# Experts 1 to 3: the first product in 2x2x2 blocks with seven products in place of eight

### What does this kernel compute?

```python
def _moe_ref(x, domain_probs, w1, w2):      # x: 3072 x 384, out of the attention
    N, D = x.shape
    E = w1.shape[0]                         # 4 experts; w1: 4 x 384 x 1024, w2: 4 x 1024 x 384
    p = domain_probs / (domain_probs.sum(-1, keepdims=True) + 1e-09)
    out = np.zeros((N, D), dtype=np.float32)
    for e in range(E):
        h = np.maximum(x @ w1[e], 0.0)
        out += p[:, e:e + 1] * (h @ w2[e])
    return out.astype(np.float32)

def reference(q, k, v, beta, ...):
    x = attention(q, k, v, beta)            # delta rule, 4 x 8 heads, 768 steps, 48 wide
    x = _moe_ref(x, ...)
    return _moe2_ref(x, ...)                # gated layer, 384 -> 1536 -> 384
```

### What does the change do?

Expert 0 keeps its form. For experts 1 to 3 the work is cut into 36 groups, each of two feature tiles by two chunks of 512 tokens (three pairs of chunks, four pairs of feature tiles, three experts). In a group, the two first row tiles of the weights (A11, A12, A22 and the sums S1 to S4) and of x (B11, B21, B22 and the sums T1 to T4) are multiplied in the Winograd form of Strassen's scheme with seven products; the third row tile (A13, A23 by B31, B32) is added with four plain products. Shared partial results are copied between PSUM banks by ScalarE (BA to BB, BA to BC, BC to BD), one goes through SBUF (BE to p5), and VectorE adds it to two banks. The second product is cut into eight pieces of six matmuls; those of a group are issued between the products of the group behind it, over three banks.

The sums of x are made by GpSimd during expert 0, split by ScalarE and VectorE, and stored to HBM; the blocks come from there and from x through twelve slots. The split weights have one set of buffers (before: two), and are renewed for the next expert pair by pair behind the group that used them last; the four sums of the weights are made by GpSimd. The raw second weights are loaded in halves. The loops of these parts are unrolled. In the diff, removed lines are left out (they stand in the kernel above), as are semaphore declarations and expert 0's own code where it only has new names.

```diff
--- before.py
+++ after.py
...
+def experts(nc, x_hi, x_lo, xc, w1, w2, early, acc, w1raw, w2raw, w1_in, room, x_first, x_first_in, ahead):
     E, D, F = w1.shape
     N = x_hi.shape[1]
     KD, KF, NCK = D // P, F // P, N // T
+    NS, NJ = NCK // 2, KF // 2
+    NG = (E - 1) * NS * NJ
     ctx = ExitStack()
     with ctx:
...
         bank = [ctx.enter_context(nc.psum_tensor(f"ebank{n}", [P, 512], F32)) for n in range(8)]
...
+        BA, BB, BC, BD, BE = bank[:5]
+        obank = bank[5:]
+        KH, pn = early.kh, early.weights
         NHB = 4
...
+        xpool = sb("xpool", [P, 9 * 2 * T], F32R)
+        hpool = sb("hpool", [P, 2, 4, 2, T], F32R)
+        wc = [sb(f"wc{part}", [P, NJ, 9, P], F32R) for part in "hl"]
+        w2s = [sb(f"w2s{part}", [P, KF, D], F32R) for part in "hl"]
+        tb = sb("tb", [P, 4, T])
+        p5 = tb[:, 0, :]
+        sums = sb("sums", [P, 4, P])
+        W = KD * T
+        xs = [x_first, [xpool[:, W * i:W * (i + 1)].rearrange("p (t n) -> p t n", n=T) for i in range(2)]]
+        w1half = [xpool[:, W * i:W * (i + 1)].rearrange("p (t f) -> p t f", f=KH * P) for i in (2, 3)]
+        w2half = [xpool[:, W * i:W * (i + 1)].rearrange("p (t d) -> p t d", d=D) for i in (4, 5)]
+        hs = [[hpool[:, 1, i, part, :] for part in range(2)] for i in range(NHB)]
+        th, tl = (hpool[:, 0, :, part, :] for part in range(2))
+        NSLOT = 12
+        def place(at, part):
+            at %= NSLOT
+            t = room if at < 3 else xpool
+            at = 2 * (at % 3 if at < 3 else at - 3) + part
+            return t[:, T * at:T * (at + 1)]
+        B11, T1, T2, B21, B31, T3, B22, B32, T4 = range(9)
+        A11, A12, A13, A22, A23, S1, S2, S3, S4 = range(9)
+        DIRECT = {B11: (0, 0), B21: (1, 0), B31: (2, 0), B22: (1, 1), B32: (2, 1)}
+        SUMMED = {T1: 0, T3: 1, T2: 2, T4: 3}
...
         x_in = [x_first_in, sem("x_in1")]
...
+        def which(g):
+            return 1 + g // (NS * NJ), g // NJ % NS, g % NJ
+        def renewed(g):
+            e, s, j = which(g)
+            return (e + 1, j) if s == NS - 1 and e + 1 < E else None
+        def direct(raw, j):
+            f = 2 * P * j
+            return (raw[:, 0:3, f:f + P], slice(A11, A13 + 1)), (raw[:, 1:3, f + P:f + 2 * P], slice(A22, A23 + 1))
...
             def _(sp):
...
+                def load_w1(e):
                     sp.dma_start(w1raw[:, :, :], w1[e].rearrange("(t p) f -> p t f", p=P)).then_inc(w1_in, 16)
...
+                def load_w2(e, half):
+                    past(sp, w2_lo, NJ * (e - 1) + NJ // 2 * half)
+                    rows = slice(F // 2 * half, F // 2 * (half + 1))
+                    sp.dma_start(w2raw[:, :, :], w2[e, rows].rearrange("(t p) d -> p t d", p=P)).then_inc(w2_in, 16)
...
+                def load_block(at):
+                    s, n = at // 9 % NS, at % 9
+                    if at >= NSLOT:
+                        g = NJ * ((at - NSLOT) // 9) + NJ
+                        sp.wait_ge({B11: p1_rdy, T1: p5_rdy, T2: u2_rdy, B21: c11_rdy, B31: c21_rdy, T3: u3_rdy,
+                                    B22: c12_rdy, B32: c22_rdy, T4: c21_rdy}[(at - NSLOT) % 9], g)
+                    if n in SUMMED and at < 9 * NS:
+                        sp.wait_ge(xc_out[s], 32)
+                    for part in range(2):
+                        if n in DIRECT:
+                            kt, half = DIRECT[n]
+                            src = (x_hi, x_lo)[part][P * kt:P * (kt + 1),
+                                                     2 * T * s + T * half:2 * T * s + T * (half + 1)]
+                        else:
+                            src = xc[part][s, :, SUMMED[n], :]
+                        sp.dma_start(place(at, part).bitcast(F32), src).then_inc(xb_in[at % NSLOT], 16)
                 for c in range(NCK):
                     sp.dma_start(acc[:, TT * c:TT * (c + 1), :], early.part[T * c:T * (c + 1), :]
                                  .rearrange("(t p) d -> p t d", p=P)).then_inc(acc_in[c > 0], 16)
                     if c == 0:
                         load_x(1, 1)
...
+                        load_w2(1, 0)
+                sp.wait_ge(first1, KH)
+                sp.wait_ge(first2, KH)
+                load_w1(1)
+                for c in range(NCK):
+                    if c + 2 < NCK:
+                        sp.wait_ge(h_rdy, KH * (c + 1))
+                        sp.wait_ge(xb_done, 4 * (c // 2) + 4)
+                        load_x(c + 2, c % 2)
+                    if c == 2:
+                        load_w2(1, 1)
+                    if c % 2:
+                        s = c // 2
+                        sp.wait_ge(tl_done, 4 * (s + 1))
+                        for part, src in enumerate((th, tl)):
+                            sp.dma_start(xc[part][s].bitcast(F32), src.bitcast(F32)).then_inc(xc_out[s], 16)
+                sp.wait_ge(w1_lo, NJ)
+                load_w1(2)
+                load_w2(2, 0)
+                sp.wait_ge(h_rdy, KH * (NCK - 1))
+                for at in range(3):
+                    load_block(at)
+                sp.wait_ge(h_rdy, KH * NCK)
+                for at in range(3, 9):
+                    load_block(at)
+                sp.wait_ge(o_used, KH * NCK)
+                for at in range(9, NSLOT):
+                    load_block(at)
+                at = NSLOT
+                for g in range(NG):
+                    while at < 9 * NG // NJ and (at - NSLOT) // 9 * NJ + NJ - 1 <= g:
+                        load_block(at)
+                        at += 1
+                    if renewed(g) and which(g)[2] == NJ // 2:
+                        load_w2(renewed(g)[0], 1)
+                    if g % (NS * NJ) == NS * NJ - 1 and 1 + g // (NS * NJ) < E - 1:
+                        e = 1 + g // (NS * NJ)
+                        sp.wait_ge(w1_lo, NJ * (e + 1))
+                        if e + 2 < E:
+                            load_w1(e + 2)
+                        else:
+                            ahead(sp)
+                        if e + 2 < E:
+                            load_w2(e + 2, 0)
             @block.gpsimd
             def _(pool):
...
+                def totals(s):
+                    for cp in range(2):
+                        pool.wait_ge(x_in[cp], 32 * (s + 1))
+                    past(pool, tl_done, 4 * s)
+                    for i, (cp, kt) in enumerate(((0, 0), (1, 0), (1, 1), (0, 1))):
+                        nc.gpsimd.tensor_tensor(tb[:, i, :], xs[cp][0][:, kt, :].bitcast(F32),
+                                                xs[cp][1][:, kt, :].bitcast(F32), ALU.add).then_inc(xb_done, 1)
+                    pool.wait_ge(xb_done, 4 * (s + 1))
+                    b11, b12, b22, b21 = (tb[:, i, :] for i in range(4))
+                    nc.gpsimd.tensor_tensor(b11, b12, b11, ALU.subtract).then_inc(t_done, 1)
+                    nc.gpsimd.tensor_tensor(b12, b22, b12, ALU.subtract).then_inc(t_done, 1)
+                    pool.wait_ge(t_done, 4 * s + 2)
+                    nc.gpsimd.tensor_tensor(b22, b22, b11, ALU.subtract).then_inc(t_done, 1)
+                    pool.wait_ge(t_done, 4 * s + 3)
+                    nc.gpsimd.tensor_tensor(b21, b21, b22, ALU.subtract).then_inc(t_done, 1)
+                def renew(e, j):
+                    k = NJ * (e - 1) + j
+                    pool.wait_ge(w1_in, 16 * e)
...
+                    nc.gpsimd.tensor_tensor(s1, a21, a22, ALU.add).then_inc(sums_done, 1)
+                    nc.gpsimd.tensor_tensor(s3, a11, a21, ALU.subtract).then_inc(sums_done, 1)
+                    pool.wait_ge(sums_done, 4 * k + 1)
+                    nc.gpsimd.tensor_tensor(s2, s1, a11, ALU.subtract).then_inc(sums_done, 1)
+                    pool.wait_ge(sums_done, 4 * k + 3)
+                    nc.gpsimd.tensor_tensor(s4, a12, s2, ALU.subtract).then_inc(sums_done, 1)
+                    pool.wait_ge(w1_hi, k + 1)
+                    pool.wait_ge(sums_done, 4 * k + 4)
+                    for raw, at in (*direct(w1raw, j), (sums[:, :, :], slice(S1, S4 + 1))):
+                        last = nc.gpsimd.tensor_tensor(wc[1][:, j, at, :], raw, wc[0][:, j, at, :].bitcast(F32),
+                                                       ALU.subtract)
+                    last.then_inc(w1_lo, 1)
+                    pool.wait_ge(w2_hi, k + 1)
+                    for f in (2 * j, 2 * j + 1):
+                        last = nc.gpsimd.tensor_tensor(w2s[1][:, f, :], w2raw[:, f % (KF // 2), :], w2s[0][:, f, :].bitcast(F32),
+                                                       ALU.subtract)
+                    last.then_inc(w2_lo, 1)
+                totals(0)
+                renew(1, 0)
+                renew(1, 1)
+                totals(1)
+                renew(1, 2)
+                renew(1, 3)
+                totals(2)
+                for e in range(2, E):
+                    for j in range(NJ):
+                        renew(e, j)
             @block.scalar
...
```

(204 more changed lines are left out.)

153 lines of the change are left out of this document (63 added, 90 removed).

### What did one profiled run look like?

How to read it: one execution, slowest core, us unless ns; L and a number is a source line. 1 busy time by engine, 2 the same in 40 slices (tenths; PEclk the granted TensorE clock), 3 DMA queues, 4 the chain that set the end, 5 groups by cost and what they waited for, 6 DMA issues and landing times. The chain is left out here.

```text
span 1652.6 us, 37312 instructions
## 1 busy us (share of the span) xinstructions
PE 1592.8 (96%) x15782; PEld 1419.3 (86%) x15782; DVE 651.6 (39%) x1173; ACT 431.1 (26%) x852; POOL 275.8 (17%) x404
## 2 busy tenths in 40 slices
PE   4899999999989999999999999999899999999999
PEld 3688888888879999999999989999788888888887
DVE  5777887888533222222222222222343222222222
ACT  3344344443323112111221111111243222222222
POOL 4644544555201103000030000000000000000000
PEclk9899999999999999999999999999999999999999
DMA  6334444543265241112211121110030000000000
GB/s 133 74 83 133 109 111 92 127 111 77 80 237 203 76 153 39 39 38 77 113 39 39 59 84 39 39 42 35 29 115 20 1 19 1 19 0 19 0 20 19
DMA packets 171740, 113.37 MB, mean 69 GB/s; under 512 B 82224, under 2 KB 151216, under 8 KB 171600
## 3 DMA queue, kind: packets, MB, share of 16 engines
q1 hardware_dynamic: 171600, 111.33, 22.9%
HBM read 92.43 MB, written 18.87 MB: 67 GB/s over the span
## 5 line engine op out<-in xcount | busy, mean ns | idle before, releaser
L1181 DVE SCALAR_TENSOR_TENSOR hl<-ebank,hh 128x512 fp32r<-128x512 f32 x168 | 116.3, 692 | 497.3 <-ACT hh L1144 497.3
L1144 ACT ACTIVATE hh<-ebank 128x512 fp32r<-128x512 f32 x168 | 100.7, 599 | 577.6 <-PE ebank L1212 577.6
L1212 PE MATMUL ebank<-w2h,hh 128*128 128x384 f32 x672 | 226.3, 337 | 0.0
L1210 PE MATMUL ebank<-w2l,hh 128*128 128x384 f32 x672 | 226.2, 337 | 0.0
L1211 PE MATMUL ebank<-w2h,hl 128*128 128x384 f32 x672 | 225.5, 336 | 0.0
L1210 PEld LDWEIGHTS ebank<-w2l,hh 128*128 128x128 f32 x672 | 126.2, 188 | 7.2 <-issue 0.6
L1406 DVE TENSOR_TENSOR prod<-gbank,gate 128x512 f32<-128x512 f32 x72 | 49.7, 690 | 208.4 <-ACT gate L1353 208.4
L1211 PEld LDWEIGHTS ebank<-w2h,hl 128*128 128x128 f32 x672 | 126.2, 188 | 5.9
L1212 PEld LDWEIGHTS ebank<-w2h,hh 128*128 128x128 f32 x672 | 126.1, 188 | 0.0
L1331 POOL COPY stage<-acc 128x1536 f32 (+1 forms) x5 | 7.4, 1473 | 600.8 <-POOLq L1070 323.5
L1210 PE MATMUL ebank<-room,w1h 128*128 128x512 f32 x252 | 98.8, 392 | 4.3 <-DVE w1l L1168 4.3
(11 more groups left out here) (173 smaller groups left out, 3229.1 us busy)
## 6 DMA issues: line engine op xcount, KB each, us to landing
room<-x_hi SPq DMA_DIRECT2D x12, 768.0 KB, 4.3
room<-x_lo SPq DMA_DIRECT2D x12, 768.0 KB, 5.8
xh<-x_hi SPq DMA_DIRECT2D x12, 768.0 KB, 4.3
xl<-x_lo SPq DMA_DIRECT2D x12, 768.0 KB, 5.8
brep<-in_beta SPq DMA_DIRECT2D x24, 256.0 KB, 5.8
k_raw<-in_k SPq DMA_DIRECT2D x12, 384.0 KB, 4.6
v_raw<-in_v SPq DMA_DIRECT2D x12, 384.0 KB, 6.1
q<-in_q SPq DMA_DIRECT2D x12, 384.0 KB, 6.4
```

Source lines behind the costliest of these rows:

```text
L1144: nc.scalar.activation(hs[i][0][:, :], bank[i][:, :], ACT.Relu).then_inc(hh_done, 1)
L1181: nc.vector.scalar_tensor_tensor(out=hs[i][1][:, :], in0=bank[i][:, :], scalar=0.0, in1=hs[i][0][:, :].bitcast(F32), op0=ALU.max, op1=ALU. ...
L1210: mm(dst, stat[0], mov[1], start=first, stop=False)
L1212: return mm(dst, stat[0], mov[0], start=False, stop=last)
```

### What were the times without the change?

| what | value |
|---|---|
| time, median of 3 runs | 1650.36 us (1649.46 to 1659.18) |
| span of the profiled execution | 1652.6 us |
| PE (TensorE matmul) busy | 1592.8 us, 96% |
| DVE (VectorE) busy | 651.6 us, 39% |
| ACT (ScalarE) busy | 431.1 us, 26% |
| POOL (GpSimd) busy | 275.8 us, 17% |
| experts stage: first and last matmul start | 480.7 us and 1184.0 us |
| moved by DMA | 113.37 MB, mean 69 GB/s |

### What was expected?

The prediction took TensorE to bound the stage and summed -24.9 + 27 + 29 + 10 + 3 to +44 us, lowered to +38 for overlap: likeliest 1688 us, range 1655 to 1710, slower by over 1% at 0.78.

### Faster or slower?

The edit cost 3.0% of the run time.

The kernel after took 1704.11 us in the median (1700.08 to 1705.98, four runs), the kernel before 1650.3 us (four runs): ratio 1.0299, 95% interval 1.027 to 1.0327. The profiled execution of after has a span of 1698.0 us, 45.4 us more than that of before. The difference lies in the stage of the experts. From its first to its last matmul's start it took 703.3 us before (480.7 to 1184.0) and 751.0 us after (478.3 to 1229.3), 47.7 us more, though it has 108 matmuls fewer.

What follows compares the result with a forecast made beforehand.

Steps and rivals of the forecast that it cites:

- TensorE bounds the stage, and 108 matmuls fewer are worth 24.9 us: Experts' stage: TensorE busy 100 of 100 us; eleven products per group instead of twelve, over 36 groups, saves 24.9 us.
- Renewing the weights costs 4.9 us in six groups, 29 us: Six groups: ScalarE and GpSimd need about 7.3 us before seeding the bank, TensorE has 2.4 us of work; 29 us lost.
- The first blocks stand in the queue behind a store and weights, 27 us: Expert 0 to expert 1: 8.75 MB on the SyncE queue takes 37 us, TensorE covers about 10; 27 us lost.
- About 5 us behind each of chunks 1 and 3 of expert 0, 10 us: Expert 0, after chunks 1 and 3: the same hand-over as in the renewal of weights costs about 5 us each.
- 3 us for the last pieces: Drain of the last pieces of the second product: about 3 us lost.
- Some of it will overlap better than I reckon, so +38: Whole sum: +44 us from the saving and the seams, lowered to +38 us for better overlap than reckoned.
- The way to the other side, seams of only 10 us and 1636 us: Seams: transfers overlap and GpSimd runs ahead, so seams cost only some 10 us in all, leaving 1636 us.

### Why was the prediction right, and which terms were off?

The forecast was a slower kernel, 38 us more (1688 us, range 1655 to 1710); measured were 1704.11 us, 53.8 us more in the medians and 47.7 us more within the stage of the experts. **The main cause:** the hand-overs between stages and experts left TensorE idle for 48.8 us where it had not been idle before, and each long wait was followed by matmuls at a granted clock of 0.50, 22.7 us in all; the seven products in place of eight gave back only about 24 us. With those hand-overs reordered, and every product as it was, the kernel took 1641.14 us, ratio 0.9933 (0.9916 to 0.9949) to the kernel before.

- *TensorE bounds the stage, and 108 matmuls fewer are worth 24.9 us.* Right. The 48.8 us of waits and 22.7 us of slow matmuls, less the 47.7 us measured, leave 23.8 us; and with 108 such matmuls put back into the kernel with its hand-overs reordered, its stage grew by 23.3 us. The copies between banks, the sums on VectorE and the cut second product cost TensorE nothing: 506 matmuls in 100 us in the groups, as before 505.
- *Renewing the weights costs 4.9 us in six groups, 29 us.* Right in mechanism and nearly in size: six waits of 4.24 us, 25.4 us (the slow matmuls behind them are a term of their own, below). In each ScalarE stood 3.91 us for four small sums (0.45 us each) that GpSimd made behind the low parts of the second weights (1.98 us). With those sums made earlier, and nothing else changed, the six waits fell to 1.3 us in total and the stage from 751.0 to 709.1 us, 41.9 us, of which some 36 us at these six waits and the rest at the hand-overs of expert 0. This one order of operations was the largest part of the loss.
- *The first blocks stand in the queue behind a store and weights, 27 us.* Right in mechanism, too large in size: the waits were 13.4 + 0.8 + 0.6 = 14.8 us. The step that failed is the rate. It was taken from the weights' load in the kernel before (3 MB, 12.6 us from issue to landing, about 250 GB/s), and gave 37 us for the 8.75 MB of stores, weights and blocks. But a time from issue to landing is no rate: that load stood behind 1.5 MB of x, issued 1 us ahead, and once these had landed and the two weight transfers were alone in flight, the queue moved 408 to 418 GB/s (584 to 590 us of that kernel). The 8.75 MB took 25.7 us, from the first store's start at 592.50 us to the ninth block's landing at 618.17 us; the rows show 374 GB/s in this wait and 406 behind it. That TensorE would cover about 10 us of it was right (25.7 less 14.8 is 10.9). The Trainium skill, *DMA: Bandwidth & Descriptors*, section "Where 436 GB/s comes from", gives about 435 GB/s as the ceiling of the fabric; this trace stays below it. The same section of the Trainium skill has transfers between HBM and SBUF bound by the HBM side at about 358 GB/s; the 374 and 406 GB/s of these rows are above that, and the measurement decides. With blocks ahead of weights and the first three ahead of the store, 8.7 us came back.
- *About 5 us behind each of chunks 1 and 3 of expert 0, 10 us.* Right: two waits of 4.31 us. With one of the two pairs of weight tiles prepared a chunk later they were gone, and the stage was 12.8 us shorter.
- *3 us for the last pieces.* Did not come; no wait of TensorE stands ahead of them.
- *"Some of it will overlap better than I reckon, so +38".* This was the step that missed. The waits alone came to 48.8 us where the sum had 69, but a term was left out altogether: the clock. The granted clock was 0.50 for 3.0 to 5.9 us behind each wait of 4.2 us or more, and with the short losses behind shorter waits this added 22.7 us. Taking the two waits of 4.31 us away in expert 0 (8.6 us; 7.3 us of idle in all) shortened the stage by 12.8 us, which shows the term a second time. The Trainium skill, *TensorE: Matmul & The Clock Gate*, section "What's actually happening", tells of a gate with these two levels, 1.2 and 2.4 GHz, that opens with activity; the trace agrees, by the rows of 0.50 and 1.00 around a wait of 4.24 us.
- *The way to the other side, seams of only 10 us and 1636 us.* It did not happen in this kernel. The kernel with its hand-overs reordered, whose seams still cost some 12 us (6.7 us of waits and 5.6 us of slower matmuls), took 1641.14 us where the kernel before took 1653.69 us, 12.6 us less; the estimate was 14 us less.

So the direction rested on the right steps, but that the sum came near was in part luck. It gave +44 us where the stage grew by 47.7 us, because two errors of about the same size met: the waits were 20 us shorter than summed, mostly at the transfers, and the clock, which the sum put at nothing, cost 22.7 us. Of the 16 us between 1688 and 1704.11 us, 6 us are the discount for an overlap that did not come, 4 us are what these errors leave, and 6 us are the part by which the medians differ more than the two profiled stages do; the cause of that part is not shown.

### What carries over to other kernels?

Fewer matmuls pay on a bound TensorE in full, but a saving of 3.5% of a stage (24.9 of 703.3 us) is smaller than what a few hand-overs cost: list, for each seam between buffers, experts or phases, what the feeding engines do in order there, and how much work TensorE has in hand. Price a wait on TensorE at its idle time plus the slow matmuls behind it (here 4.24 us idle, then 1.5 to 2.8 us more), which also means that a wait cut from 4.2 to 0.2 us returns more than it lasted. Before giving up a scheme whose steady part is sound, look for small operations that stand behind large ones in an engine's own order: here four sums of 0.45 us for each pair of weight tiles, moved ahead of two operations of 1 us, brought back 42 us of the stage.

### What did the runs show of the hardware that was not expected?

Matmuls behind a wait of 4.24 us started 0.43 us apart for 512 columns (0.231 us steady) at a granted clock of 0.50, while waits of 0.22 us, in the kernel with the weights' sums made earlier, were followed by 0.28 us of loss at a clock of 1.00. Of its two waits of 2.6 us one was followed by 0.3 us at 1.00 and the other by 1.9 us at 0.50; with the renewal also moved to the middle of a group, both were followed by 1.6 us at 0.50. So the second price is not in proportion to the wait, and a wait of 2.6 us can have it or not. VectorE could go from 23 to 53 us and ScalarE from 14 to 30 us of busy time in 100 us without changing TensorE's rate.

One queue moved 374 to 406 GB/s with many transfers in flight in the kernel after, and no less with two. In the kernel before, two weight transfers of 1.5 MB each were issued 1 us behind the two transfers of a chunk of x (0.75 MB each), the last of which landed by 584.70 us; the second weight transfer landed 13.8 us after its issue. These are windows from that time on (the last two columns are DMA share and GB/s):

```profile
584.00:588.00 4.00, 4.00 (x21) 3.52 (x20) 1.25 (x2) 1.20 (x2) 0.00 (x0) 1.00 1.02 418
588.00:590.00 2.00, 2.00 (x12) 1.78 (x11) 0.14 (x1) 0.00 (x0) 0.00 (x0) 1.00 1.09 408
```

So the long time to landing came from what stood ahead in the queue, not from a low rate.
